# Splitting the mix's weight chunks at attention's tiles 5 to 10 in a fused attention and mixture kernel

### Which function is being tuned?

```python
# attention, per chunk of 32 queries
scores = scale * q_c @ k_full.T;  a = exp(scores - max);  out = (a / sum) @ v_full
# channel mix, x: [2, 768, 512]
xk = mu_k * x + (1.0 - mu_k) * x_prev
xr = mu_r * x + (1.0 - mu_r) * x_prev
k = np.maximum(xk @ w_k, 0.0)
v = k * k @ w_v
r = 1.0 / (1.0 + np.exp(-(xr @ w_r)))
x = r * v
# experts: e follows from argmax of x @ w_gate, or is the expert of the token before
h = np.maximum(x[b, s] @ w1[e], 0.0)
out[b, s] = p[e] * (h @ w2[e])
```

### What does the change do?

Chunks 0 to 3 are split at tiles 5 to 8 and not at tiles 2 to 5; chunks 4 and 5 stay at tiles 9 and 10. The fetches of chunks 0 and 1 wait for the scores of tiles 5 and 6 (a count of 6 and 7) and not for those of tiles 1 and 2. The fetch of a later chunk waits, as before, for the split two chunks ahead of it.

```diff
-CHUNK_AT = {2: 0, 3: 1, 4: 2, 5: 3, 9: 4, 10: 5}
+CHUNK_AT = {5: 0, 6: 1, 7: 2, 8: 3, 9: 4, 10: 5}
...
                 if n >= 2:
                     pool.wait_ge(wlo_done, n - 1)
                 else:
-                    pool.wait_ge(scores_done, n + 2)
+                    pool.wait_ge(scores_done, n + 6)
                 if n == len(CHUNK_AT):
                     pool.wait_ge(pv_done, NT - 2)
                 pool.dma_start(RAW[n % 2][:], wmix[:, n * CH1:(n + 1) * CH1]).then_inc(raw_loaded[n % 2], 16)
```

### What did one profiled run look like?

How to read it: one execution, slowest core, us unless ns; L and a number is a source line. 1 busy time by engine, 2 the same in 40 slices (tenths; PEclk the granted TensorE clock), 3 DMA queues, 4 the chain that set the end, 5 groups by cost and what they waited for, 6 DMA issues and landing times.

```text
span 457.7 us, 10352 instructions
## 1 busy us (share of the span) xinstructions
PE 422.5 (92%) x3942; PEld 367.3 (80%) x3943; DVE 299.3 (65%) x701; ACT 210.4 (46%) x312; POOL 60.3 (13%) x77
## 2 busy tenths in 40 slices
PE   2787799999899999999999999999999999999990
PEld 2565698798698898988977798989899789889870
DVE  3567877765676786668867787523652479759760
ACT  2435586635336346254374226212431475575550
POOL 0000000000011100111001202302020221213100
PEclk9957899999899999999999999999999999999996
DMA  8989743599992280730191239902770369788730
GB/s 301 336 271 356 247 129 93 160 397 403 399 351 85 96 318 0 266 149 23 52 362 41 101 107 383 402 8 71 213 245 0 124 204 328 229 278 306 232 136 15
DMA packets 26895, 94.03 MB, mean 205 GB/s; under 512 B 3742, under 2 KB 3870, under 8 KB 26848
## 3 DMA queue, kind: packets, MB, share of 16 engines
q1 hardware_dynamic: 20640, 76.30, 46.0%
q0 software_dynamic: 5920, 17.10, 11.2%
q10 hardware_dynamic: 288, 0.02, 0.0%
HBM read 61.56 MB, written 33.67 MB: 208 GB/s over the span
## 4 chain that ended last, share of the span: by engine, by line
PE 69%; DMA 11%; DVE 11%; issue 4%; ACT 2%; SPq 1%; POOL 0%; DVEq 0%; ACTq 0%; POOLq 0%
PE PS L771 15%; PE PS L786 15%; PE PS L500 10%; PE PS L567 9%; PE PS L684 4%; PE PS L550 4%; PE PS L667 4%; DMA RAW<-wmix 3%; PE PS L642 2%; DVE EL L1359 2%; DMA WGB<-wrows 2%; DMA VV<-tiles 2%; DVE KK L1194 1%; DMA STC<-ST 1%; DMA FL<-AB 1%
## 5 line engine op out<-in xcount | busy, mean ns | idle before, releaser
L1359 DVE TENSOR_TENSOR EL<-ERAW,EH 128x1024 fp32r<-128x1024 f32 x60 | 71.3, 1220 | 7.1 <-ACT EH L938 6.2
L938 ACT ACTIVATE EH<-ERAW 128x1024 fp32r<-128x1024 f32 x60 | 61.1, 1058 | 18.9 <-DMA ERAW<-wexp 9.9
L500 PE MATMUL PS<-XHI,WHI 128*128 128x256 f32 x192 | 55.8, 291 | 0.0
L500 PE MATMUL PS<-XHI,WLO 128*128 128x256 f32 x192 | 54.2, 282 | 0.0
L500 PE MATMUL PS<-XLO,WHI 128*128 128x256 f32 x192 | 54.1, 282 | 0.0
L771 PE MATMUL PS<-XSH,EH 128*128 128x256 f32 x192 | 51.1, 281 | 0.0
L771 PE MATMUL PS<-XSL,EH 128*128 128x256 f32 x192 | 51.0, 281 | 0.0
L771 PE MATMUL PS<-XSH,EL 128*128 128x256 f32 x192 | 51.0, 281 | 0.0
L567 PE MATMUL PS<-WHI,KHI 128*128 128x512 f32 x96 | 39.3, 409 | 1.7 <-DVE KLO L1196 0.9
L786 PE MATMUL PS<-EH,HH 128*128 128x512 f32 x96 | 38.5, 401 | 0.0
L567 PE MATMUL PS<-WHI,KLO 128*128 128x512 f32 x96 | 38.4, 400 | 0.0
(11 more groups left out here) (210 smaller groups left out, 885.5 us busy)
## 6 DMA issues: line engine op xcount, KB each, us to landing
ERAW<-wexp SPq DMA_DIRECT2D x64, 512.0 KB, 5.3
expert_rows<-ZR SPq DMA_DIRECT2D x6, 4112.0 KB, 16.8
QK<-tiles SPq DMA_DIRECT2D x12, 656.0 KB, 5.7
VV<-tiles SPq DMA_DIRECT2D x12, 520.0 KB, 5.7
XR<-expert_rows POOLq DMA_DIRECT2D x21, 257.0 KB, 3.2
RAW<-wmix POOLq DMA_DIRECT2D x10, 512.0 KB, 6.2
WGB<-wrows SPq DMA_DIRECT2D x9, 256.0 KB, 5.5
CO<-consts SPq DMA_DIRECT2D x1, 328.0 KB, 4.0
```

Of the source, the lines that this page charges most:

```text
L500: last = nc.tensor.matmul(PS[q % 2][:, half * 256:half * 256 + 256], w[:, c:c + P], x[:, k, :], start=n == 0, stop=n == 11)
L938: nc.scalar.activation(expert_part(EH1, EH2, w, c), ERAW[c][:], ACT.Copy).then_inc(ehi_done, 1)
L1359: nc.vector.tensor_tensor(expert_part(EL1, EL2, w, c), ERAW[c][:], expert_part(EH1, EH2, w, c).bitcast(F32), ALU.subtract).then_inc(elo_do ...
```

### How long did it take before?

| | us |
|---|---|
| median of 3 runs | 455.75 (453.8 to 458.48) |
| profiled execution, its own time | 459.33 |
| its span | 457.7 |
| TensorE busy | 422.5 (92%) |
| VectorE busy | 299.3 (65%) |
| ScalarE busy | 210.4 (46%) |
| GpSimd busy | 60.3 (13%) |
| RAW, ten fetches: issue to landing, lowest / median / highest | 3.7 / 6.2 / 8.0 |
| WHI, ten copies: median of one | 1.049 |
| WLO, ten subtractions: median of one | 1.220 |
| mean granted TensorE clock | 0.965 |

### What was predicted before the run?

The prediction took attention to be bound by its transfers up to about 50 us. A gain of 5.5 us less 3.4 us put the first product about 2 us earlier: 455.75 - 2 = 453.8 us, range 450.3 to 457.5.

### Faster or slower?

Run time went up by 0.77%.

| | before | after |
|---|---|---|
| median, us | 456.04 (453.68 to 458.52, 13 runs) | 459.93 (457.81 to 462.82, 13 runs) |
| ratio, 95% interval | 1 | 1.0077 (1.0052 to 1.0101) |
| span of the profiled execution, us | 457.7 | 459.4 |
| its own time, us | 459.33 | 460.99 |

The kernel became slower by 3.9 us. The forecast was 453.8 us, with a range that ended at 457.5. Two later comparisons of the same pair gave 1.0145 (1.0095 to 1.0195) and 1.0064 (1.0026 to 1.0102).

A forecast was written before the change was run, and what follows sets the result against it.

The forecast's parts named there:

- The gain of 5.5 us: Attention's early tiles: tile 5 ending 3 to 4 us earlier plus 2.4 us of vanished wait, together about 5.5 us.
- The price of 3.4 us up to the product: Tiles 6 to 8, which had no split: delays of tiles 6 and 7 and a held first product, together 3.4 us.
- Attention is bound by its transfers up to about 50 us: Attention up to about 50 us: DMA engines 0.91 to 0.98 busy, TensorE working 2.52 of 5 us.
- one or two chunks fewer: Before the mix's first product: four or five chunks fetched instead of six, worth 1.5 to 3.0 us.
- Tile 5 ends 3 to 4 us earlier: Early tiles: less fetch traffic and three fewer 1.2 us splits on VectorE end tile 5 3 to 4 us earlier.
- 2.4 us more come from the wait ahead of the fourth chunk's split: VectorE before chunk 3's split: its idle wait of 2.42 us was expected to vanish.
- Tiles 6 and 7 lose about 1.1 us each: Tiles 6 and 7: added splits, with little idle time before them, and ScalarE copies delay each by about 1.1 us.
- The fourth chunk's low part ends about 1.2 us after the scores of tile 11: Start of the mix's first product: it needs chunk 3's low part, about 1.2 us after tile 11's scores, and is held.
- Behind the product TensorE is nearly always busy: After the mix's first product: the kernel's end moves along with the product, about 2 us earlier.
- The way to a slower kernel that the prediction named: Tiles up to 8: saved traffic did not set tile 5's pace, splits cost 3.4 us in full; about 459 us.

### Why was the prediction wrong?

The forecast was a sum: 5.5 us gained by tile 6, less 3.4 us lost from tile 6 to the mix's first product, so a product about 2 us earlier and nothing lost behind it. Two steps of it failed. The gain of 5.5 us was mis-sized: it measured 1.9 us. And the slower clock of TensorE behind the product was put at nothing: it cost about 1.7 us. The product came 1.7 us later by the means of the traces (56.18 against 54.51 us), not 2 us earlier. The price of 3.4 us up to the product was nearly right in total: 3.6 us.

The main cause of the slower kernel: the mix's weights are multiplied as a high and a low part, and VectorE makes the low one. By splitting the fourth weight chunk at tile 8, the change puts its low part behind tile 8's normalisation on VectorE, and the mix's first product, with the rest of the kernel behind it, waits for it. In three traces of the changed kernel the product started 3.05 us after that normalisation began, in two of the kernel before 1.11 and 1.24 us. Behind that wait, of up to 1.95 us, TensorE's clock stood at half under the product in two of the three traces, and soon behind it in the third: from the product to tile 11's normalisation the changed kernel then needed 14.75 to 15.81 us, the kernel before 13.49 and 13.88. Together tile 8 to tile 11 took 17.80 to 18.86 us in place of 14.73 and 14.99, 3.6 us more by the means; all other stages give 0.9 us of it back, and the mean spans differ by 2.7 us (the medians, 456.04 and 459.93 us, by 3.9 us). With nothing changed but the wait, put ahead of the three multiplications of the product's first half that read the fourth chunk, the changed kernel took 457.11 us, a ratio of 1.002 (0.9982 to 1.0059) to the kernel before, where it had 461.53 us and 1.0145 (1.0095 to 1.0195) on the same chip, and that stage took 16.28 us.

Point by point:

- "Attention is bound by its transfers up to about 50 us, so one or two chunks fewer are worth 1.5 to 3.0 us." Not borne out where it was tested. With the fetches of the first two chunks put back early and only the splits late, the kernel took 458.94 us, 1.0075, no more than the changed kernel, and tile 8's normalisation began at 52.33 us as in the changed kernel's first trace. From 10 to 20 us the traffic of the changed kernel fell from 325 to 251 GB/s, and tile 3 came no earlier by the means (29.35 against 29.26 us). A DMA share of 0.91 says that the engines are busy, not that the next tile waits for them. The changed kernel does issue five fetches ahead of the product and not six; what that one is worth was not measured by itself.
- "Tile 5 ends 3 to 4 us earlier, and 2.4 us more come from the wait ahead of the fourth chunk's split; together 5.5 us." This is the term that was mis-sized. By the means of the traces tile 6's normalisation started 1.9 us earlier (41.64 against 43.52 us), and two traces of the same kernel before differ by 2.2 us there. The wait was 2.42 us in one trace of the kernel before and 1.61 us in the other; the split now at tile 5 has at most 0.38 us of it, but from tile 5's to tile 6's normalisation only 0.2 us were saved by the means (5.60 against 5.85 us). The 3 to 4 us were not worked out from the prices beside them, the two terms add up to 5.4 to 6.4 us of which the sum took the low end, and it hung on one execution which was itself 3.3 us above its kernel's median.
- "Tiles 6 and 7 lose about 1.1 us each." Right in kind: they took 11.12 to 11.83 us in place of 9.81 and 9.82, 1.7 us for the two. A kernel with two splits put on them, and none at tile 8, had a ratio of 1.0012 (0.997 to 1.0053): no loss is shown, but the interval has room for 2.4 us, and part of what these tiles cost was paid by a product that started 0.2 us after tile 8's normalisation.
- "The fourth chunk's low part ends about 1.2 us after the scores of tile 11 and holds the first product." The mechanism was right and priced too low: the pause was 1.71, 1.04 and 1.95 us, the delay against the kernel before 1.9 us by the means. Nothing was charged for the clock. The product and the work up to its second half, the same instructions without idle time, took 4.81 us in two traces of the changed kernel, with the clock at half, and 2.93 us in the second trace of the kernel before, with the clock at full but for the first of them. With eight extra multiplications put into the pause the product was as late (3.01 us behind the normalisation), the same stretch took 3.30 us, and the kernel took 458.12 us, a ratio of 1.0032 (0.9998 to 1.0066).
- "Behind the product TensorE is nearly always busy, so the end moves along." Right from tile 11's normalisation to the end: the traces show 388.3 and 388.6 us before, 386.7 to 388.3 us after. Between the product and tile 11 it was not: TensorE was busy there, but slower, and 1.7 us were lost.
- The way to a slower kernel that the prediction named (no early gain, the price in full, about 459 us) is close in its number to what happened, in part by luck: -1.9 + 1.7 + 1.9 + 1.7 us by stage, less 0.7 us behind. The price up to the product was as named; a gain of 1.9 us that it put at nothing and a loss of 1.7 us to the clock that it did not name about cancel.

What stays open: the fourth chunk split late by itself took 457.44 us, 1.002 (0.9981 to 1.0059), although its trace shows the same 3.05 us and a pause of 2.91 us. By its one trace it lost 2.9 us from tile 8 to tile 11, but its tiles 6 and 7 carried no split and took 9.82 us, and it was at tile 8 at 51.13 us, where the kernel before was at 52.23 and 54.44 us. The changed kernel loses at tiles 6 and 7 what it gained before them and enters tile 8 with nothing in hand (53.13 against 53.34 us by the means). So the full loss needs the wait and the splits on tiles 6 and 7 together; by the stages this would account for most of it, but no run separates it from a difference in the clock, and from tile 11 to the end the traces of all these kernels scatter from 385.6 to 388.6 us. What sets the clock at the product is open too: in one trace it rose while TensorE stood still. Nor is it explained why the same pair gave 1.0145 once and 1.0064 another time.

### What carries over to other kernels?

When preparation work is moved later in a loop, look first at the earliest reader of its last piece and at what the piece stands behind in its engine's order. Here the reader's wait could be put right ahead of the three multiplications that read the last chunk, and that took the kernel from 461.53 to 457.11 us where both were timed on one chip (2.0 to 2.6 us by the changed kernel's other two ratios, 1.0064 and 1.0077). Price a pause on TensorE with the clock behind it, and don't take a stage's gain from one trace before knowing how far two traces of the same kernel lie apart.

### What did the runs show of the hardware?

- TensorE's clock stood at half of full speed (0.50, 1.2 GHz) or at full (2.4 GHz), and where it changed moved from execution to execution. At the first product, one 128 x 256 multiplication took 0.41 us in two traces of the changed kernel and 0.28 us in the third. The clock rose 2.5 us into the product with the wait moved, and some 6 us into it in the changed kernel's first trace, with transposes and attention's small multiplications between and TensorE busy throughout. The Trainium skill, "TensorE: Matmul & The Clock Gate", Part 1 on the clock gate, says that the throttled state is the default and that activity releases it, and that the number of slow multiplications differs from run to run. The traces agree on the second point. In the third trace the clock rose (0.50 to 0.99) in the pause of 1.95 us, right behind the scores, which had run at half clock, so a rise need not fall inside the work.
- Eight multiplications whose result is thrown away, 2.07 us long and placed in a wait, came with a full clock 1.16 us after the product's start (3.13 us after the first of the eight), against some 6 us, and a stage from tile 8 to tile 11 of 16.87 us, against 17.80 to 18.86 us. The kernel took 458.12 against 461.53 us, ratios of 1.0032 and 1.0145; against the changed kernel's other ratios, 1.0077 and 1.0064, the intervals overlap, so the gain in total time is not shown for certain.
- With a pause of 2.91 us that began at full clock, the clock did not fall until 1 us after the pause had ended, and 128 x 256 multiplications went from 0.28 to 0.42 us in the middle of the product.
